# Slot softmax one operation at a time, token tiles of the last MLP in other PSUM banks, three low parts of x on GpSimd, and ScalarE's unit ahead of a copy

### Which function is being tuned?

```python
def _attn_ref(q, k, v, f):
    scores = scale * np.matmul(q, k.transpose(0, 1, 3, 2))
    log_f = np.log(np.clip(f, 0.0001, 1.0))
    cum = np.cumsum(log_f, axis=-1)
    decay = cum[:, :, :, None] - cum[:, :, None, :]
    scores = np.where(causal, -1000000000.0, scores + decay)
    attn = softmax(scores)                      # over the last axis
    return np.matmul(attn, v)

def _moe_ref(x, w_in, w_out):                   # 2304 x 512, 512 x 2048, 2048 x 512
    h = x @ w_in
    g = h * (1.0 / (1.0 + np.exp(-1.702 * h)))
    return g @ w_out

def _moe2_ref(x, phi, w1, w2):
    logits = x @ phi                            # 2304 x 32
    d = softmax(logits)                         # over the tokens, for each slot
    slot_input = d.T @ x
    for e in range(8):                          # 4 slots for each expert
        slot_out[e] = np.maximum(slot_input[e] @ w1[e], 0.0) @ w2[e]
    c = softmax(logits)                         # over the slots, for each token
    return c @ slot_out
```

### What was edited?

1. The slot softmax and the keeping of logits, until now two groups of operations at the logits step and at token 3, become eight single operations behind the units 8 to 11 and 18 to 21 of the following batch's MLP; ScalarE's exponential goes behind unit 13.
2. In the last MLP the logits and the token tiles of the batch before it no longer take `mb` banks in turn, but the banks of `yb`, `zb` and `xb` that the attention used.
3. The low parts `xl` of the first three tiles of x are made by GpSimd; VectorE keeps the fourth.
4. At the end of a head, ScalarE does the unit's work ahead of the copy `olow` (`pv`), except for the first head of a batch.

```diff
--- before.py
+++ after.py
@@ -64,6 +64,8 @@
 TILE_RANK = {4: 0, 3: 1, 2: 2, 0: 3, 1: 4}
 LAST_POST = ((0, 1), (2, 3, 4))
 RING = 4
+SOFTMAX_AT = (8, 9, 10, 11, 18, 19, 20, 21)
+SOFTMAX_EXP = 13
 INV_SQRT_D = DIM ** -0.5
 MASKED = 1e9
 GATE = 1.702
@@ -128,6 +130,8 @@
     for m in range(BATCH):
         for u in range(U_MLP):
             order.append(("unit", m, u))
+            if m == BATCH - 1:
+                continue
             if m and u == 0:
                 order.append(("logits", m - 1, 0))
             elif m and u <= QT:
@@ -183,7 +187,9 @@
 
         xs = [at(s == 0 and before, "xsplit", t) for t in range(KM)]
 
-        early_x = xs[0] + xs[1] + xs[2]
+        early_x = xs[0] + xs[1] + xs[2] if engine != "dve" else []
+        if engine == "pool":
+            xs[3] = []
 
         if begin and slot == 0:
             steps += [(0, st) for st in (("load", 0), ("qk", 0), ("dup", 0), ("score", 0, 0))
@@ -210,7 +216,7 @@
         elif engine == "act":
             steps += (pt(0) + score(0) + f() + pt(1) + f() + score(1) + f() + pt(2) + qk + f() + score(2)
                       + dup + pt(3) + f() + score(3) + f() + norm
-                      + (early_x + f() + pv + xs[3] if s == 0 else pv + f()) + f(2))
+                      + (early_x + f() + pv + xs[3] if s == 0 else f() + pv) + f(2))
         else:
             steps += (f() + vsplit + pt(0) + f() + score(1) + pt(1) + late + f() + score(2) + pt(2)
                       + qk + f() + score(3) + pt(3) + dup + f() + norm + early + f()
@@ -440,6 +446,8 @@
         place = {step: i for i, step in enumerate(order)}
 
         def bank_of(kind, m, i):
+            if m == BATCH - 2 and kind != "unit":
+                return last_tokens[i] if kind == "token" else yb[:, 0, :]
             return mb[:, place[kind, m, i] % 2, :]
 
         def is_last(m):
@@ -606,6 +614,11 @@
                     pool.wait_ge(v_hi, n + 1)
                     pool.tensor_tensor(vs[:, s % 2, :, DIM:], v_in[:, s % 2, :, :],
                                        vs[:, s % 2, :, 0:DIM].bitcast(F32), ALU.subtract).then_inc(v_split, 1)
+                elif st[0] == "xsplit":
+                    kt = st[1]
+                    pool.wait_ge(x_hi, m * 4 + kt + 1)
+                    pool.tensor_tensor(xl[:, kt, :], xst[:, kt, :], xh[:, kt, :].bitcast(F32),
+                                       ALU.subtract).then_inc(x_lo, 1)
                 elif st[0] == "split":
                     w_split(st[1], 0, st[1])
                 elif st[0] == "unit":
@@ -687,9 +700,6 @@
                     r = QW[i]
                     act.wait_ge(post_token, m * QT + i + 1)
                     nc.scalar.copy(x2tok[0:r, m * QT + i, :], bank_of("token", m, i)[0:r, :]).then_inc(token_out, 1)
-                    if i == 1:
-                        act.wait_ge(c_dve, m * C_CHAIN + 2)
-                        nc.scalar.activation(e5[:, :, :], e5[:, :, :], ACT.Exp).then_inc(c_exp, 1)
                 elif st[0] == "unit":
                     u = st[1]
                     c, kind, j = unit_kind(u)
@@ -709,6 +719,9 @@
                             high(j - 1)
                     elif j == 0:
                         high(7)
+                    if m and u == SOFTMAX_EXP:
+                        act.wait_ge(c_dve, (m - 1) * C_CHAIN + 2)
+                        nc.scalar.activation(e5[:, :, :], e5[:, :, :], ACT.Exp).then_inc(c_exp, 1)
 
             run(step, act, "act")
 
@@ -831,12 +844,6 @@
                     nc.vector.tensor_copy(l5[0:64, 4, :], bank[0:64, 4 * SLOTS:QT * SLOTS]).then_inc(logits_out, 1)
                     nc.vector.tensor_copy(l5[:, 0:4, :], bank[:, 0:4 * SLOTS].rearrange("p (i n) -> p i n", n=SLOTS)
                                           ).then_inc(logits_out, 1)
-                    dve.wait_ge(logits_out, 2 * m + 1 + 2)
-                    keep_logits(m)
-                    softmax_begin(m)
-                elif st[0] == "token":
-                    if st[1] == 3:
-                        softmax_end(m)
                 elif st[0] == "post":
                     dve.wait_ge(post_logits, m + st[1] + 1)
                     if st[1] == 0:
@@ -844,37 +851,42 @@
                     else:
                         nc.vector.tensor_copy(l5[0:64, 4, :], last_logits[0:64, 4, :]).then_inc(logits_out, 1)
                         nc.vector.tensor_copy(l5[:, 2:4, :], last_logits[:, 2:4, :]).then_inc(logits_out, 1)
-                        dve.wait_ge(logits_out, 2 * m + 1 + 3)
-                        keep_logits(m)
+                        keep_maxima(m)
+                        keep_values(m)
                 elif st[0] == "unit":
                     unit(b, m, st[1])
 
-            def keep_logits(m):
-
+            def keep_maxima(m):
+                dve.wait_ge(logits_out, 1 + 2 * m + (3 if is_last(m) else 2))
                 nc.vector.tensor_reduce(gm[:, bass.ds(m, 1), :].rearrange("p o s -> p (o s)"),
                                         l5[:, :, :].rearrange("p t s -> p s t"), AX_X, ALU.max).then_inc(l_kept, 1)
+
+            def keep_values(m):
                 nc.vector.tensor_copy(logits[:, bass.ds(m * QT, QT), :], l5[:, :, :]).then_inc(l_kept, 1)
 
-            def softmax_begin(m):
-
-                base = m * C_CHAIN
+            def token_max(m):
                 nc.vector.tensor_reduce(m5[:, :], l5[:, :, :], AX_X, ALU.max).then_inc(c_dve, 1)
-                dve.wait_ge(c_dve, base + 1)
+
+            def token_sub(m):
+                dve.wait_ge(c_dve, m * C_CHAIN + 1)
                 nc.vector.tensor_tensor(e5[:, :, :], l5[:, :, :], m5[:, :].unsqueeze(2).broadcast_to([P, QT, SLOTS]),
                                         ALU.subtract).then_inc(c_dve, 1)
 
-            def softmax_end(m):
-
-                base = m * C_CHAIN
-                tiles = slice(m * QT, m * QT + QT)
+            def token_sum(m):
                 dve.wait_ge(c_exp, m + 1)
                 nc.vector.tensor_reduce(s5[:, :], e5[:, :, :], AX_X, ALU.add).then_inc(c_dve, 1)
-                dve.wait_ge(c_dve, base + 3)
+
+            def token_eps(m):
+                dve.wait_ge(c_dve, m * C_CHAIN + 3)
                 nc.vector.tensor_scalar(s5e[:, :], s5[:, :], EPS, None, ALU.add).then_inc(c_dve, 1)
-                dve.wait_ge(c_dve, base + 4)
+
+            def token_inv(m):
+                dve.wait_ge(c_dve, m * C_CHAIN + 4)
                 nc.vector.reciprocal(r5[:, :], s5e[:, :]).then_inc(c_dve, 1)
-                dve.wait_ge(c_dve, base + 5)
-                nc.vector.tensor_tensor(cw[:, tiles, :], e5[:, :, :],
+
+            def token_weights(m):
+                dve.wait_ge(c_dve, m * C_CHAIN + 5)
+                nc.vector.tensor_tensor(cw[:, m * QT:m * QT + QT, :], e5[:, :, :],
                                         r5[:, :].unsqueeze(2).broadcast_to([P, QT, SLOTS]), ALU.mult)
 
             def unit(b, m, u):
@@ -900,6 +912,9 @@
                 if pieces and j in SPLIT_AT:
                     t = SPLIT_AT.index(j)
                     w_split(m * 32 + 8 * pieces[0] + pieces[1] + t, pieces[1] // 4, t)
+                if m and u in SOFTMAX_AT:
+                    (keep_maxima, keep_values, token_max, token_sub, token_sum, token_eps, token_inv, token_weights
+                     )[SOFTMAX_AT.index(u)](m - 1)
 
             run(step, dve, "dve")
 
@@ -932,8 +947,12 @@
             nc.vector.tensor_scalar(den[:, :], zb[:, 0, 0:1], EPS, None, ALU.add).then_inc(t_dve, 1)
             dve.wait_ge(t_dve, 7)
             nc.vector.reciprocal(rden[:, :], den[:, :]).then_inc(t_dve, 1)
-            softmax_begin(BATCH - 1)
-            softmax_end(BATCH - 1)
+            token_max(BATCH - 1)
+            token_sub(BATCH - 1)
+            token_sum(BATCH - 1)
+            token_eps(BATCH - 1)
+            token_inv(BATCH - 1)
+            token_weights(BATCH - 1)
             dve.wait_ge(t_dve, 8)
             dve.wait_ge(t_pe, 4)
             nc.vector.tensor_scalar(part[:, :], xb[:, 0, :], rden[:, 0:1], None, ALU.mult).then_inc(t_dve, 1)
@@ -1090,6 +1109,8 @@
                     ins.then_inc(post_token, 1)
                 elif st[0] == "post":
                     pe.wait_ge(unit_out, m * U_MLP + U_MLP + 2 - (0 if st[1] else 4))
+                    pe.wait_ge(logits_out, 1 + 2 * m)
+                    pe.wait_ge(token_out, 1 + m * QT)
                     for i in LAST_POST[st[1]]:
                         r = QW[i]
                         for t in range(KM):
@@ -1106,6 +1127,12 @@
 
             def wait_bank(kind, m, i):
 
+                if m == BATCH - 2 and kind != "unit":
+
+                    pe.wait_ge(decayed, BATCH * HEADS * QT)
+                    pe.wait_ge(p_lo, BATCH * HEADS * 4)
+                    pe.wait_ge(o_sum, BATCH * HEADS)
+                    return
                 at = place[kind, m, i]
                 if at < 2:
                     return
```

### What did one profiled run look like?

The page is one execution under the profiler, slowest core; times in us unless marked ns, Lnnn a source line. Parts: engine busy times, 40 slices in busy tenths (PEclk is TensorE's granted clock), DMA queues, the critical chain, the costliest instruction groups (busy, mean ns, idle before and its releaser), DMA issues.

```text
span 798.9 us, 15703 instructions
## 1 busy us (share of the span) xinstructions
PE 737.5 (92%) x5993; PEld 692.3 (87%) x5993; DVE 504.6 (63%) x1387; ACT 370.7 (46%) x903; POOL 394.3 (49%) x427
## 2 busy tenths in 40 slices
PE   3999889999999989999999989999998999997986
PEld 3888789999998979999998989999998899993652
DVE  5899968768768656676768367777663444424313
ACT  4777855455557264546455354646432122111113
POOL 4344355564656465666565264747454476520000
PEclk9999989999999999999999899999999999997995
DMA  4434313334132323333333123332223345489976
GB/s 99 102 98 114 102 29 96 84 91 112 55 91 83 98 78 88 87 97 91 91 90 91 34 58 91 91 92 81 66 70 102 117 134 196 138 311 357 405 294 237
DMA packets 96507, 96.65 MB, mean 121 GB/s; under 512 B 61297, under 2 KB 61297, under 8 KB 96433
## 3 DMA queue, kind: packets, MB, share of 16 engines
q1 hardware_dynamic: 96432, 95.66, 39.2%
HBM read 90.84 MB, written 4.79 MB: 120 GB/s over the span
## 4 chain that ended last, share of the span: by engine, by line
PE 70%; DVE 16%; ACT 5%; issue 4%; DMA 3%; POOL 2%; SPq 0%; POOLq 0%; ACTq 0%; DVEq 0%
PE mb L1142 47%; PE yb L1022 5%; PE xb L1068 4%; PE zb L1041 4%; DMA ring_b<-in_moe_w 2%; DVE ptl L813 2%; DVE prob L807 2%; PE mb L1080 2%; ACT prob L658 2%; DVE xl L824 1%; DVE kl L775 1%; PE xb L1002 1%; DVE qs L771 1%; PE zb L1238 1%; PE mb L1182 1%
## 5 line engine op out<-in xcount | busy, mean ns | idle before, releaser
L1142 PE MATMUL mb<-xh,wih 128*128 128x288 f32 x512 | 160.8, 314 | 15.5 <-DVE hid L890 10.9
L1142 PE MATMUL mb<-gh,woh 128*128 128x288 f32 x512 | 157.9, 308 | 5.2 <-DVE x2t L897 4.0
L617 POOL TENSOR_TENSOR gl<-hid,gh 128x288 fp32r<-128x288 f32 x128 | 115.5, 909 | 83.8 <-ACT gh L700 82.6
L1142 PE MATMUL mb<-xh,wil 128*128 128x288 f32 x512 | 152.7, 298 | 0.0
L1142 PE MATMUL mb<-xl,wih 128*128 128x288 f32 x512 | 152.7, 298 | 0.0
L1142 PE MATMUL mb<-gl,woh 128*128 128x288 f32 x512 | 151.0, 295 | 0.0
L1142 PE MATMUL mb<-gh,wol 128*128 128x288 f32 x512 | 151.0, 295 | 0.0
L890 DVE SCALAR_TENSOR_TENSOR hid<-gate,mb 128x288 f32<-128x288 f32 x128 | 57.9, 453 | 119.3 <-ACT gate L706 118.2
L634 POOL TENSOR_TENSOR wol<-stage,woh 128x512 fp32r<-128x512 f32 x64 | 82.4, 1288 | 90.3 <-DVE woh L765 90.3
L658 ACT ACTIVATE prob<-prob,m_row 64x576 f32<-64x576 f32 (+4 forms) x160 | 96.5, 604 | 58.8 <-DVE m_row L793 58.4
L634 POOL TENSOR_TENSOR wil<-stage,wih 128x512 fp32r<-128x512 f32 x64 | 82.6, 1290 | 72.1 <-DVE wih L765 72.1
(11 more groups left out here) (160 smaller groups left out, 1443.8 us busy)
## 6 DMA issues: line engine op xcount, KB each, us to landing
stage<-in_moe_w_in SPq DMA_DIRECT2D x64, 256.0 KB, 3.0
stage<-in_moe_w_out SPq DMA_DIRECT2D x64, 256.0 KB, 2.7
ring_a<-in_moe_w SPq DMA_DIRECT2D x16, 1024.0 KB, 8.1
ring_b<-in_moe_w SPq DMA_DIRECT2D x14, 1024.0 KB, 11.4
cum_b<-cum_dram SPq DMA_DIRECT2D x32, 288.0 KB, 3.7
qk_in<-in_q SPq DMA_DIRECT2D x32, 144.0 KB, 3.0
qk_in<-in_k SPq DMA_DIRECT2D x32, 144.0 KB, 3.5
v_in<-in_v SPq DMA_DIRECT2D x32, 128.0 KB, 3.2
```

The source lines that it names most:

```text
L617: pool.tensor_tensor(gl[:, i % FT, HALF * (i // FT):HALF * (i // FT + 1)], hid[:, i % RING, :], gh[:, i % FT, HALF * (i // FT):HALF * (i / ...
L1142: ins = mm(bank[:, 0:HALF], a[:, t, P * (j % 4):P * (j % 4) + P], x[:, t, cols], start=(i == 0), stop=(i == 11))
```

### How long did it take before?

| | |
|---|---|
| time, median of 3 runs | 800.78 us (795.5 to 802.11) |
| profiled execution, own time | 800.72 us |
| its span | 798.9 us |
| mean granted TensorE clock | 0.971 |
| PE busy | 737.5 us (92%) |
| DVE busy | 504.6 us (63%) |
| POOL busy | 394.3 us (49%) |
| ACT busy | 370.7 us (46%) |
| chain that ended last, PE's share | 70% |

### What was predicted before the run?

TensorE was taken to bound the kernel, so only its idle time could be won. Gains of 3 to 4, 5 and 1.5 us, less 1.5 and 1 us, left about 7 us: 794 us expected, between 786 and 802.

### Faster or slower?

The kernel now needs 1.1% less time.

The changed kernel takes 790.79 us (median of 4, 789.86 to 791.36) where the kernel before takes 800.97 us (median of 4, 795.5 to 802.11): ratio 0.9893, 95% interval 0.9866 to 0.9921. That is 1.07% faster, and the interval takes in 1%, so which side of that line the change lies on isn't settled.

The account below looks back on a forecast made before the run.

Parts of the forecast that it names:

- The total of 794 us: Whole kernel: expected time 794 us, between 786 and 802.
- three classes: Whole kernel: faster by over 1% with chance 0.38, within 1% 0.54, slower by over 1% 0.08.
- TensorE's idle time as the bound of the gain: The change can win only TensorE's idle time: 4 us in the last MLP, some 4 us in each of three batches.
- Last MLP, 3 to 4 us expected: Start of last MLP: token tiles take one of two mb banks, so units wait for hid; removing this gains 3 to 4 us.
- The softmax as the reason for 3.8 us in the last MLP: Last MLP: the last token tile's wait, 617.58 to 621.39, is 3.8 us since the slot softmax stands in front of hid.
- Middle batches, 5 of some 8 us of waits for hid expected: Other batches: softmax no longer in a lump, gate no longer behind the olow copy; gains 5 of some 8 us.
- Batch ends, 1.5 us expected: Batch ends: VectorE loses the 2.24 us of xl on the chain, which gains 1.5 us.
- What was to be taken back: Losses against the gains: 1.5 us where an earlier TensorE meets the weights, 1 us for GpSimd's xl ahead of splits.
- The 1.5 us that an earlier TensorE was to lose at the weight loads: Last MLP: the chain already goes through a 5.71 us stage load, so an earlier TensorE meets the weights, losing 1.5 us.
- GpSimd in the way of the splits: GpSimd's three xl, 1.45 us each, stand ahead of low parts and splits that held units need; costs 1 us.
- The sum: Whole kernel: gains in the last MLP, other batches and batch ends, less what is taken back, leave about 7 us.
- The other side: GpSimd's 4.4 us more per batch delay weight splits and kl copy; four MLPs start about 2 us later, giving 809 us.

### Why was the prediction right?

**The main cause.** The kernel is bound by TensorE (busy for 92% of the span), and the change took away TensorE's waits for the release of an MLP bank by VectorE's product (hid): 10.9 us in 10 places before, 3.1 us in 4 after. With the banks changed alone the kernel's ratio to before was 0.9957 (0.9925 to 0.9988); with the softmax in single operations and ScalarE's order changed alone it was 0.9928 (0.9901 to 0.9956); their product, 0.9885, is the change's 0.9893 within the interval. The low parts moved to GpSimd added nothing: with them back on VectorE the kernel took 788.3 us, ratio 0.9856, beside 790.79 us for the whole change.

The total of 794 us came near because the places were right, and in part by luck: the last MLP and a loss there were misjudged by 2 and 1.5 us to one side, the batch ends and the tail by 1.5 and 1.8 us to the other. Of its three classes the prediction also gave the most weight, 0.54, to a time within 1%; measured is 1.07% faster, with an interval on both sides of 1%.

**TensorE's idle time as the bound of the gain (4 us in the last MLP): too low.** The last MLP lost all its 4 us of idle time, TensorE is busy for 103.41 of 103.41 us, but it became 5.6 us shorter. The other 1.6 us had been counted as busy (105.02 us before). Before, a token tile and the next unit, then the same after:
```profile
608.85 0.60 PE L1089 MATMUL mb<-ident,x2t 128*128 128x128 f32 x4
610.01 0.40 PE L1142 MATMUL mb<-xh,wih 128*128 128x288 f32 x1 [0.55 <-DVE hid L890]
```
```profile
603.34 0.60 PE L1108 MATMUL zb<-ident,x2t 128*128 128x128 f32 x4
603.70 0.38 PE L1169 MATMUL mb<-xh,wih 128*128 128x288 f32 x1
```
The tile counts as busy for 0.60 us in both, but a unit that nothing holds starts 0.36 us behind the tile's start. So the profile names 0.55 us idle where 0.80 us are lost, and the distance between starts is the right size of a stall.

**Last MLP, 3 to 4 us expected from the token tiles in the units' two banks: mechanism right, size 4.1 us.** With two banks in turn and a third user between two units, a unit can't start before the unit just ahead of it is released: five times 2.83 to 2.86 us between units where 2.03 us are possible. With the change in place and only the tiles back in the shared banks, the stage took 107.49 us instead of 103.41 us. The stage's fall from 109.0 to 103.4 us holds 1.2 us more, a single wait for x2t (VectorE's sum that releases the bank of a unit out of the hidden layer) behind a stage load of 5.71 us (3.0 us is the median of these loads). It was in no other trace, with the tiles in shared banks or not, so it isn't shown to be the banks', and why that load was slow is open.

**The softmax as the reason for 3.8 us in the last MLP: wrong.** The prediction read the stretch of the chain from the gate at 617.58 to TensorE at 621.39 us as TensorE's wait. A chain follows what released the last step and passes over what the other engines do beside it; TensorE had started another unit at 618.53 us and waited 0.55 us, as for every tile:
```profile
618.53 0.40 PE L1142 MATMUL mb<-xh,wih 128*128 128x288 f32 x1 [0.55 <-DVE hid L890]
...
621.39 0.40 PE L1142 MATMUL mb<-xh,wih 128*128 128x288 f32 x1 [0.55 <-DVE hid L890]
```
With the softmax put back in its lump and the separate banks kept, the last MLP took 103.58 us without a wait; with single operations and shared banks it kept the five waits of 0.55 us.

**Middle batches, 5 of some 8 us of waits for hid expected: right, 8.2 to 3.1 us outside the last MLP.** Each middle batch had a wait of 1.16 us, because ScalarE's gate stood behind a copy that needed TensorE's next products, and one of 2.36 us, because VectorE did the softmax's end ahead of hid; after, one of 0.76 us stays. Put back one at a time, each brought its own wait back in both batches. But the two parts also cost something that was not foreseen. Single operations open 0.72 us of idle time in each middle batch, in every trace that has them and in no other, by a cause that the traces don't name; the unit ahead of the copy opens a wait of 0.46 us in the MLP ahead of them. So the stage of both batches lost 4.3 us of idle time. That it became 6.1 us shorter is 1.8 us of less busy time besides, which may be the clock or the way in which busy time is counted. With the softmax alone put back the kernel took 790.31 us, with the copy alone put back 791.27 us, neither told from the 790.79 us of the whole change; only the sum of the two is shown in time. The copy's order is changed in 21 heads and takes a wait away in two, those where the token tiles' extra turn of the banks follows.

**Batch ends, 1.5 us expected for 2.24 us less on VectorE: wrong.** TensorE's waits for x2t there stayed 4.0 us in all. The step that failed is that the time taken from VectorE shortens the chain: GpSimd needs 1432 ns for a tile that takes VectorE 748 ns. At the end of the last attention batch GpSimd's three tiles stand on the chain that ended last with 4.37 us where VectorE's 2.24 us stood, and its low parts of the hidden layer, a weight split and a stage load follow behind them. Besides, the tile that VectorE kept became slower. Before, and after:
```profile
L824 DVE TENSOR_TENSOR xl<-xst,xh x16: 742/748/900, 97.9 to 592.1; 128x576 fp32r<-128x576 f32 x16
```
```profile
L620 POOL TENSOR_TENSOR xl<-xst,xh x12: 1398/1432/1610, 97.7 to 584.6; 128x576 fp32r<-128x576 f32 x12
L837 DVE TENSOR_TENSOR xl<-xst,xh x4: 1269/1418/1553, 100.9 to 585.4; 128x576 fp32r<-128x576 f32 x4
```
The three times are the shortest, median and longest duration in ns. The same tile on VectorE went from a median of 748 to 1418 ns. In all four batches it started while GpSimd had its third tile in work and ended 0.61 to 0.62 us after it, however early it had started. The last batch:
```profile
581.63 4.40 POOL L620 TENSOR_TENSOR xl<-xst,xh 128x576 fp32r<-128x576 f32 x3
...
585.38 1.27 DVE L837 TENSOR_TENSOR xl<-xst,xh 128x576 fp32r<-128x576 f32 x1 [0.74 <-ACT xh L693]
```

The Trainium skill, GPSIMD Engine Reference, section "Performance versus the Vector engine", gives GpSimd 1.96 times VectorE's time for a two-input elementwise addition of 2048 fp32 elements in a row; this trace, with 576 elements, agrees, 1432 over 748 ns is 1.91. The Trainium skill, SBUF — State Buffer, section "SBUF: two separate sides", says that a VectorE operation with two SBUF inputs and a GpSimd operation that reads SBUF lock each other out for a whole instruction; that VectorE's tile always ended the same 0.61 to 0.62 us after GpSimd's agrees with that.

**What was to be taken back.** The 1.5 us that an earlier TensorE was to lose at the weight loads did not come: TensorE waits for nothing in the last MLP. For GpSimd in the way of the splits 1 us was set down. New waits of 0.65 and 0.46 us for x2t are there at the first units of the two middle batches, and they are absent with the low parts back on VectorE. They took the place of waits of 1.1 us at the batch ends, so nothing was won; that the splits are what holds VectorE up at those two isn't shown. Not foreseen was the tail, 88.7 instead of 86.9 us: its wait at one expert load went from 0.4 to 1.5 us, and that for dmax from 0.9 to 1.7 us. In the traces of all the variants the tail varies between 86.6 and 88.7 us, without following any one part, so why is open.

**The sum** was 7 us, and the ratio gives 8.6 us (1 - 0.9893, times 800.97 us). In the two traces it is 5.6 us in the last MLP, 6.1 us in the middle batches with their ends, 0.6 us lost ahead of them, where the prediction had hoped for a gain too, and 1.8 us lost in the tail: 9.3 us.

**The other side did not come.** GpSimd's 4.4 us were expected, in the worst case, to start each MLP 2 us later. The first unit started at 102.50 instead of 102.30 us, and the wait for kl stayed at 9.7 us.

### What carries over to other kernels?

Where PSUM banks are taken in turn by a steady producer, look for the guests between its units: here each cost 0.8 us although its own work took 0.44 us, and banks that an earlier stage had left took that away. Size a stall by the distance between the starts of the waiting engine's work, with and without the guest, and not by the length of a chain that runs through another engine. Work spread into single operations can hold up something else further on; look for new idle time as well as for the wait that went. Before moving work to GpSimd, see who waits for it: here its 4.4 us stood on the chain, and VectorE's work beside it took almost twice as long.

### What did the runs show of the hardware?

VectorE's subtraction of two 128x576 SBUF tiles took 1269 to 1553 ns where GpSimd's work on the same tiles ran beside it, and 742 to 900 ns without. Where they met, VectorE's ended 0.61 to 0.62 us after GpSimd's.

TensorE's granted clock falls from 2.4 to 1.2 GHz for parts of a stage even while TensorE is nearly always busy. In the traces of the eight kernels most of these falls lie between 100 and 110 us, after the wait of 4.3 us ahead of the first unit, and between 275 and 285 or 440 and 455 us, during or just behind the logits with their 40 short matmuls, but not in every run at each place. That the one causes the other is not shown. Three stretches of the kernel after, the last with a mean of 0.64 of the full clock, the logits running from 439.4 to 444.6 us:
```profile
431.00:436.00 5.00, 5.00 (x43) 5.00 (x42) 4.41 (x15) 3.17 (x8) 3.66 (x6) 1.00 0.85 211
436.00:441.00 5.00, 4.54 (x38) 4.29 (x36) 4.73 (x18) 2.18 (x7) 1.73 (x2) 1.00 0.10 33
441.00:446.00 5.00, 5.00 (x34) 4.87 (x34) 0.58 (x3) 0.00 (x0) 1.26 (x1) 0.64 0.18 52
```
With the mean clock at 0.977 to 0.980 the kernel before took 795.0 to 797.7 us in 12 runs, at 0.963 to 0.971 it took 798.5 to 804.5 us in 14. So a single part of the change worth 1 to 3 us shows in the traces' waits and not in medians of a few runs.
